# Attention, gated MLP and routed experts in one launch: slots spread evenly over the attention steps, weight casts shared out, and the embeddings' root taken earlier

## The diff under test

Four things are edited. `begun` keeps three slots for every step still to come before a new block is there, and gives no step more than four. ACT casts one piece behind each slot instead of two, the even ones; POOL casts the odd pieces itself. The embeddings are fetched in step 1 instead of 3, and their squares and root are taken on ACT in step 4 instead of 7, behind that step's exponentials; DVE's part and the store of the normalised rows follow in step 5. SP asks for two pieces behind each slot as before.

```diff
--- before.py
+++ after.py
@@ -141,16 +141,20 @@
     FIRST = last_step(0) + OUT
     LASTK = STEPS + OUT - 1
 
-    EMB_AT, EN_AT = FIRST + 2, FIRST + 4
+
+    EMB_AT, EN_AT = FIRST - 1, FIRST + 4
 
     EARLY = FIRST - 1
 
 
     ALONE = 2 * KC + 4
     begun = [0]
+    there = [FC * sum(last_step(blk) + OUT <= it for blk in range(NBLK)) for it in range(LASTK)]
     for it in range(LASTK):
-        there = FC * sum(last_step(blk) + OUT <= it for blk in range(NBLK))
-        begun.append(max(begun[-1], min(there, (it + 1 - FIRST) * (FC * (NBLK - 1) - 2) // (LASTK - FIRST))))
+
+        spare = min(there[n] - 3 * (n - it) for n in range(it, LASTK))
+        pace = (it + 1 - FIRST) * (FC * (NBLK - 1) - 2) // (LASTK - FIRST)
+        begun.append(max(begun[-1], min(spare, pace, begun[-1] + 4)))
 
     def slots(it):
         return range(begun[it], begun[it + 1]) if it < LASTK else range(begun[LASTK], SLOTS + LAG)
@@ -403,7 +407,7 @@
 
         def split_by_act(m):
 
-            return range(min(ALONE + 2 * m, W_PIECES), min(ALONE + 2 * m + 2, W_PIECES))
+            return range(min(ALONE + 2 * m, W_PIECES), min(ALONE + 2 * m + 1, W_PIECES))
 
         LAST = FC * (NBLK - 1)
 
@@ -496,13 +500,14 @@
                 if it == FIRST:
                     for n in range(FIRST + 5, ALONE + 4):
                         fetch_w(n)
-                if it == 3:
+                if it == 1:
                     sp.dma_start(emb_rows, emb).then_inc(ld_emb, 16)
                     sp.dma_start(tau_sb[:], tau.rearrange("(a b) -> a b", a=1).to_broadcast([P, 1])).then_inc(ld_tau, 16)
                 for m in slots(it):
                     for n in split_by_act(m):
                         if n + 4 < W_PIECES:
                             fetch_w(n + 4)
+                            fetch_w(n + 5)
                 if it == EMB_AT + 1:
                     sp.wait_ge(dve_emb, 3)
                     sp.dma_start(en_dram, emb_rows).then_inc(st_en, 16)
@@ -544,12 +549,12 @@
         def _(pool):
             def split_w(n):
                 hi, lo = w_split(n)
-                if n < ALONE:
+                if n < ALONE or n % 2:
                     pool.wait_ge(ld_w[n % 4], 16 * (n // 4 + 1))
                     pool.tensor_copy(hi, w_raw[n % 4]).then_inc(pool_wh, 1)
-                    pool.wait_ge(pool_wh, n + 1)
+                    pool.wait_ge(pool_wh, min(n, ALONE) + max(n - ALONE, 0) // 2 + 1)
                 else:
-                    pool.wait_ge(act_wh, n - ALONE + 1)
+                    pool.wait_ge(act_wh, (n - ALONE) // 2 + 1)
                 pool.tensor_tensor(lo, w_raw[n % 4], hi, ALU.subtract).then_inc(pool_wl, 1)
```

## The program it belongs to

```
scores = (q @ k.T) / 8 - slope[head] * |i - j|, only 0 <= i - j < 128     # 4 batches, 8 heads, 576 tokens, 64 wide
attn   = softmax(scores) @ v
x      = attn as (2304 tokens, 512)
h      = x @ w_in                               # 512 -> 2048
x      = (h * clip(h + 3, 0, 6) / 6) @ w_out    # 2048 -> 512
logits = unit(x) @ unit(expert_emb).T / tau     # 8 experts, norms by a square root
e      = argmax(logits); gate = softmax(logits)[e]
out    = gate * (max(x @ w1[e], 0) @ w2[e])     # 512 -> 1024 -> 512
```

## Where the time went without the edit

| what | value |
|---|---|
| runs | 854.14, 854.22, 857.86 us (median 854.22) |
| profiled execution | 855.23 us, span 853.1 us |
| busy, share of the span | PE 97%, DVE 56%, ACT 47%, POOL 28% |
| 26 to 76 us, busy of 50.0 us | PE 44.70, DVE 26.56, ACT 35.04, POOL 34.39 |
| 76 to 200 us, busy of 124.0 us | PE 122.50, DVE 79.41, ACT 63.26, POOL 0.00 |
| POOL at 28.39 and 29.08 us | cast of a piece 0.61 us, remainder 1.28 us |
| ACT, cast of a piece | 0.62 us |

### Profiler output for the unedited kernel

The page is one execution under the profiler, slowest core; times in us unless marked ns, Lnnn a source line. Parts: engine busy times, 40 slices in busy tenths (PEclk is TensorE's granted clock), DMA queues, the critical chain, the costliest instruction groups (busy, mean ns, idle before and its releaser), DMA issues.

```text
span 853.1 us, 18689 instructions
## 1 busy us (share of the span) xinstructions
PE 825.5 (97%) x6508; PEld 707.0 (83%) x6508; DVE 476.1 (56%) x1469; ACT 402.2 (47%) x1066; POOL 236.3 (28%) x252
## 2 busy tenths in 40 slices
PE   5899999999999999999999999999999999999997
PEld 4787888888888888888888888878888888888885
DVE  7645576565666666656666567776554434555000
ACT  4576545545545455455454335643334343434342
POOL 5953000000000000000000101277666556566533
PEclk9999999999999999999999999999999999999999
DMA  8653312012111121111000006584445544452100
GB/s 243 186 167 116 130 33 79 32 39 63 51 51 45 32 64 50 51 62 45 20 27 1 27 2 189 165 273 152 135 159 172 161 147 132 148 150 89 38 24 11
DMA packets 54428, 80.20 MB, mean 94 GB/s; under 512 B 11752, under 2 KB 28136, under 8 KB 54210
## 3 DMA queue, kind: packets, MB, share of 16 engines
q1 hardware_dynamic: 50050, 67.58, 25.9%
q0 software_dynamic: 4000, 11.29, 4.1%
q10 hardware_dynamic: 288, 0.13, 0.1%
HBM read 69.51 MB, written 11.30 MB: 95 GB/s over the span
## 4 chain that ended last, share of the span: by engine, by line
PE 85%; DMA 4%; POOL 3%; DVE 3%; ACT 2%; issue 1%; SPq 1%; POOLq 0%; ACTq 0%; DVEq 0%
PE ps_h L805 22%; PE ps_y L820 20%; PE ps_h L938 16%; PE ps_s L977 15%; PE ps_out L759 3%; PE ps_y L962 2%; PE ps_s L722 2%; POOL win_lo L553 2%; DMA en_all<-in_moe_w_out 1%; PE ps_out L977 1%; DMA y_scratch<-gate_tok 1%; PE ps_out L907 1%; DMA en_all<-in_moe_w_in 1%; PE ps_s L741 1%; POOL wout_lo L553 1%
## 5 line engine op out<-in xcount | busy, mean ns | idle before, releaser
L805 PE MATMUL ps_h<-x_hi,win_hi 128*128 128x256 f32 x576 | 170.5, 296 | 8.1 <-DVE gated L1338 5.1
L805 PE MATMUL ps_h<-x_hi,win_lo 128*128 128x256 f32 x576 | 163.4, 284 | 0.0
L805 PE MATMUL ps_h<-x_lo,win_hi 128*128 128x256 f32 x576 | 163.2, 283 | 0.0
L805 PEld LDWEIGHTS ps_h<-x_hi,win_hi 128*128 128x128 f32 x576 | 110.0, 191 | 17.9 <-issue 4.6
L1083 ACT CAST gated_hi<-gated 128x256 fp32r<-128x256 f32 x144 | 58.4, 406 | 137.1 <-PE ps_y L820 103.1
L1344 DVE TENSOR_TENSOR gated_lo<-gated,gated_hi 128x256 fp32r<-128x256 f32 x144 | 62.6, 435 | 105.0 <-ACT gated_hi L1083 105.0
L820 PE MATMUL ps_y<-wout_hi,gated_hi 128*128 128x512 f32 x288 | 114.2, 397 | 0.0
L820 PE MATMUL ps_y<-wout_hi,gated_lo 128*128 128x512 f32 x288 | 114.0, 396 | 0.0
L820 PE MATMUL ps_y<-wout_lo,gated_hi 128*128 128x512 f32 x288 | 112.3, 390 | 0.0
L805 PEld LDWEIGHTS ps_h<-x_lo,win_hi 128*128 128x128 f32 x576 | 110.2, 191 | 2.4
L594 POOL MEMSET arena<- 128x64 bf16 x2 | 0.2, 152 | 401.6 <-DVE x_lo L1318 401.6
(11 more groups left out here) (228 smaller groups left out, 1559.0 us busy)
## 6 DMA issues: line engine op xcount, KB each, us to landing
arena<-in_moe_w SPq DMA_DIRECT2D x64, 512.0 KB, 4.5
arena<-in_v SPq DMA_DIRECT2D x40, 128.0 KB, 3.2
y_scratch<-y_sb SPq DMA_DIRECT2D x9, 512.0 KB, 3.8
arena<-in_v SPq DMA_DIRECT2D x16, 256.0 KB, 3.2
en_all<-in_moe_w_in SPq DMA_DIRECT2D x16, 256.0 KB, 3.5
en_all<-in_moe_w_out SPq DMA_DIRECT2D x16, 256.0 KB, 2.9
arena<-in_q SPq DMA_DIRECT2D x31, 128.0 KB, 2.3
arena<-in_k SPq DMA_DIRECT2D x31, 128.0 KB, 2.9
```

The source lines that it names most:

```text
L805: last = pe.matmul(ps_h[m % 2][:, 0:TB], a[:, c, w], r[:, c, x], start=n == 0, stop=n == 3 * KC - 1)
```

## A guess before measuring

TensorE was taken to bound the kernel from step 5 on. 854.2 less 3.2 (weight stretch) and 0.8 (even steps) gave 850.2, stated as 850.3 us, with 8 chances in 10 for 847.5 to 853.3 us.

## Timing with the edit

Run time went down by 0.67%.

The changed kernel took 849.60 us (median of seven, 848.02 to 851.73), the kernel before beside it 854.61 us (853.81 to 857.86). The ratio is 0.9933, 95% interval 0.9917 to 0.9948. In a second session it was 0.9943 (0.9930 to 0.9957). The ratios are taken over all the runs and put the change at 5.7 and 4.9 us; the two medians lie 5.0 us apart. The profiled execution took 849.08 us, with a span of 847.4 us.

What follows compares the result with a forecast made beforehand.

Steps and rivals of the forecast that it cites:

- only TensorE's own gaps can be won: From step 5 on TensorE bounds the kernel, busy 122.5 of 124 us between 76 and 200 us; only its gaps count.
- 3.2 us from the weight stretch: Up to 80 us, TensorE's two later waits for `gated`, 1.45 and 1.7 us, should vanish: about 3.2 us in all.
- ScalarE waits for the earlier piece of each pair: Up to 80 us, casting half as many pieces, ScalarE waits for earlier ones; it had stood 1.38 us before 37.55.
- the first table load falls into ScalarE's wait, and the second delays the first clip: Steps 4 and 5: first load mostly inside ScalarE's 2.19 us wait at 27.68; second delays clip and TensorE about 1.4 us.
- the table loads leaving step 7 removes the wait near 70 us: Loads at 64.13 and 68.50, 1.28 us each, leave the stretch up to 80 us; its two later waits should vanish.
- GpSimd has room for ten casts: GpSimd takes ten casts of about 0.61 us, some 6 us, having stood 9.0 us waiting for ScalarE's casts.
- the pieces are split no later than before: In the stretch up to 80 us, GpSimd's splitting should come no later, as it had stood 9.0 us for ScalarE's casts.
- The other side that was named: GpSimd's pieces come late, plus step 5's table load: some 3 us new TensorE waits before 76 us, 857 us; slower 0.06.
- 0.8 us from even steps, and the `x_lo` waits stay: Behind 76 us uneven steps go, worth perhaps 0.8 us; most of the 2.7 us of `x_lo` waits stay.

## Afterwards

### Why the prediction was right

It forecast 850.3 us, 847.5 to 853.3, and the changed kernel took 849.6 us (ratio 0.9933, interval 0.9917 to 0.9948). The main cause is the one it named: sharing the weight casts between ScalarE and GpSimd takes away most of TensorE's waits for `gated` before 76 us. With the casts alone shared these waits fell from 5.1 (4.7 in a second profile) to 2.0 us, and the kernel took 0.9971 of the time before. The slot plan alone gave 0.9977 and the root's move alone 0.9985; the three multiply to 0.9933, the ratio of all together. Each of these ratios is known to 0.001 or 0.0015 only, so they don't rank the casts above the plan, and the exact agreement is luck; the traces are what puts the casts first. From TensorE's first slot to the clip of slot 16 the kernel with the casts alone took 58.3 us, the three profiles of the code before 60.6 to 61.6 us, which is 2.3 to 3.3 us more; the plan is worth 1.4 us behind that slot. The plan and the casts together, with the root where it was, gave 0.9937 and 0.9948, so on top of the plan's 0.9977 the casts bring another 0.3 to 0.4%.

That the sum came out is in part luck too. It took off 3.2 and 0.8 us, the traces show 2.6 and 1.4 us: two errors of 0.6 us that cancel.

- **That only TensorE's own gaps can be won.** Right. In the changed kernel its waits for `gated` before 76 us fell from 5.1 to 2.5 us, and ScalarE's clips, one in each slot, show 2.6 us gained by slot 16.
- **3.2 us from the weight stretch.** The size is about right (2.6 us); its parts were not. The forecast put the longest wait, 1.7 us, among the two late ones; it was the first, 1.65 us near 38 us, and the late ones were 1.45, 0.45 and 1.51 us. The first went, and the wait behind the new table load was 1.30 us for a predicted 1.4. But the wait of 1.45 us near 58 us, forecast to vanish, is still 1.22 us: ScalarE, with half the casts, still stands 4.21 us for a weight piece there. With the values of a later group asked for behind that piece instead of ahead of it, it landed 1.6 us earlier, and ScalarE then stood 3.54 us for the next, since GpSimd hadn't left the buffer.
- **That ScalarE waits for the earlier piece of each pair.** True for the first wait: the clip behind it started at 36.71 instead of 38.07 us, although the first clip was 1.5 us late. But ScalarE wasn't freed of standing for pieces; that rose from 5.7 to 10.3 us. It was freed of ten casts and of two table loads in step 7, and was busy for 4.2 us less between 26 and 76 us.
- **That the first table load falls into ScalarE's wait, and the second delays the first clip.** Right: the two loads with the squares and the root took 3.5 us, of which 2.2 had been idle, and the first clip came 1.51 us late.
- **That the table loads leaving step 7 removes the wait near 70 us.** In part. With the casts alone shared and the loads still in step 7, it had shrunk from 1.51 to 0.43 us; with the loads put back into step 7 of the changed kernel it was 0.41 and 0.74 us in two profiles, and in the changed kernel it is gone. What the move brings there it costs at 31 us: within the changed kernel its worth could not be measured, 0.9943 with it and 0.9948 without in the same session.
- **GpSimd has room for ten casts.** Right, but not that the pieces are split no later than before: some were later, one by 3.6 us (61.3 against 57.7 us) and the last by 1.4 us (2.4 and 0.3 us against the second profile of the kernel before). TensorE waited for none of them. With all twenty casts on GpSimd it was busy for 47.94 of 50 us and still just in time; with TensorE a little earlier, TensorE stood 1.48 us for a piece at 69 us. The other side that was named, 857 us, did not come.
- **0.8 us from even steps, and the `x_lo` waits stay.** The reading was right, the term too small: the plan alone gained 1.41 us between slots 16 and 128. The 1.1 us of waits for ScalarE's copies went, which were in sight, and 0.2 us of the waits for `x_lo`.
- **What wasn't in the sum.** Terms of 2.6 and 1.4 us make 4.0 us, and the spans differ by 5.7. In the profile of before TensorE's clock lay at half for some 3.4 us near 496 us, worth 1.5 us; in the changed kernel's it kept its full clock there. That is chance in the two executions: the changed kernel with the root back in step 7 or with all casts on GpSimd had the same fall at the same place, and the kernel before, profiled again, had its fall at 14 to 26 us instead. The timed ratio of 0.9933, about 5.7 us, was 0.9943 in the second session, about 4.9 us, nearer to what the marks bear out.

Whether the changed kernel suffers such falls less often than the one before is open, and nothing says that it does. Its two profiles had none before the last 4 us and both of before's did; but of the eight profiles with the plan and with casts moved off ScalarE five had the fall behind the sixteen matmuls (between 490 and 501 us), of the other six two. The mean granted clock of the timed runs was 0.9973 in its first session, and 0.9946 in its second, where the kernel before beside it had 0.9957. Among runs of one kernel 0.001 less clock goes with about 0.36 us more time, an estimate from all these runs, so the higher clock of the first session may be some 1.0 us of its gain; the clocks of the kernel before are not on record there. The two sessions differ by 0.8 us.

### What to carry to other kernels

Work given away by an engine that isn't the bottleneck is worth what the bottleneck had waited behind it, and not its own duration: the ten casts take some 6 us, and what counted were the 3.1 us by which TensorE's waits fell. The relieved engine can stand longer for its transfers than before and the kernel still gain. A delay moved out of one stretch costs what it finds no idle time for: two table loads placed in a wait of 3.98 us left the first clip almost where it was (28.88 against 28.58 us), and the same loads in front of the first work of a new stage made it 1.51 us late. To tell effects of less than a microsecond, compare the start of one repeated instruction across traces, look at the clock and at the first transfers before crediting the rest to the change, and profile the kernel before twice.

### What the runs showed of the hardware

- **VectorE takes longer beside GpSimd.** `gated_lo`, a VectorE operation on two SBUF inputs, took 0.43 us in the middle from 100 to 300 us, where GpSimd is idle. From 26 to 76 us the median was 0.43 us before, 0.67 us in the changed kernel, with ten casts on GpSimd (0.84 us in its second profile), and 1.13 us with all twenty; single ones took up to 1.5 us. Over all fourteen profiles, those whose first 0.4 us lay beside one of GpSimd's subtractions took 1.12 us in the middle, those beside nothing of GpSimd's 0.43 us. So the work that GpSimd took over also cost VectorE time. The changed kernel has a wait of TensorE of 0.2 us for `gated_lo` that the kernel before hasn't; whether the casts make it isn't shown, for with the root's move alone there was one of 0.3 us, and with all twenty casts on GpSimd one of 0.4 us. The Trainium skill ("GPSIMD Engine Reference", Specifications) says that GpSimd shares its SBUF interfaces with VectorE and contends with operations with two SBUF inputs; the trace agrees.
- **A table load costs its 1.28 us and nothing more that shows.** In the changed kernel one starts at 26.38 us, right behind an instruction's end, and the root at 27.68. The Trainium skill ("ScalarE: Activation LUTs", What ACT_TABLE_LOAD costs) gives about 1.28 us for the load, with which the trace agrees, and about as much again for a drain, which the trace doesn't show: from the load's start to the next activation are 1.30 us.
- **TensorE's clock falls to half at a few places, in some executions only.** It did so between 490 and 501 us, behind sixteen matmuls of eight columns, in seven of the fourteen profiles; between 14 and 26 us, behind waits for the first transfers, in five; between 532 and 540 us, behind a wait of 3.1 us for gathered rows, in the profile of the casts alone and the second one of the root's move alone; and from 367 to 371 us behind waits of 0.48 and 1.33 us in the first one of the root's move alone. Behind the sixteen matmuls it cost 1.5 us; an execution had up to three, or none. In the last 1 to 4 us of every profile the clock is at half as well; TensorE's last matmul lies ahead of that.
- **One gather can take 2.4 us longer in some executions.** TensorE waited 3.11 and 3.07 us for the gathered rows near 533 us in the two profiles just named, at most 0.74 us in the kernel before and in the changed one, and at most 1.3 us in the other profiles. With the fall of the clock behind it that made these executions some 4 us longer, in a stretch that no edit touches.
